# Turning attention's weighted sums back by transposing DMAs instead of TensorE

**Profiler page.** How to read it: one execution, slowest core, us unless ns; L and a number is a source line. 1 busy time by engine, 2 the same in 40 slices (tenths; PEclk the granted TensorE clock), 3 DMA queues, 4 the chain that set the end, 5 groups by cost and what they waited for, 6 DMA issues and landing times.

```text
span 660.1 us, 12945 instructions
## 1 busy us (share of the span) xinstructions
PE 650.6 (99%) x4218; PEld 608.8 (92%) x4218; DVE 468.3 (71%) x819; ACT 418.0 (63%) x884; POOL 285.6 (43%) x339
## 2 busy tenths in 40 slices
PE   8899999999999999999999999999999999999998
PEld 8799999999999999989999899999999999999986
DVE  7899999999999987864444765444543478767565
ACT  7788888888888787754444454355443347556554
POOL 3556666555566343265555555777754100000000
PEclk9999999999999999999999999999999999999999
DMA  5765544555553321011222222111221212222322
GB/s 138 178 157 142 128 124 120 132 143 150 145 136 102 90 96 49 17 49 65 71 76 80 67 71 71 65 65 65 64 65 33 67 46 65 65 65 64 129 81 95
DMA packets 36238, 59.85 MB, mean 91 GB/s; under 512 B 7968, under 2 KB 14336, under 8 KB 36192
## 3 DMA queue, kind: packets, MB, share of 16 engines
q1 hardware_dynamic: 35968, 59.03, 32.0%
q10 hardware_dynamic: 224, 0.23, 0.1%
HBM read 36.72 MB, written 4.62 MB: 63 GB/s over the span
## 4 chain that ended last, share of the span: by engine, by line
PE 90%; DVE 5%; DMA 2%; issue 2%; ACT 1%; SPq 0%; DVEq 0%; ACTq 0%
PE psum L1720 20%; PE psum L1690 16%; PE psum L1612 10%; PE psum L1578 10%; PE psum L1590 9%; PE psum L1652 9%; PE psum L1738 8%; PE psum L1553 3%; DMA rawA<-in_moe_w_in 2%; PE psum L1762 2%; PE psum L1623 2%; PE psum L1533 1%; DVE neg_max L1179 1%; DVE k_A L1419 1%; DVE x L1382 1%
## 5 line engine op out<-in xcount | busy, mean ns | idle before, releaser
L1190 DVE TENSOR_TENSOR probs_T_lo<-psum,probs_T_hi 128x384 fp32r<-128x384 f32 x192 | 97.4, 548 | 4.4 <-ACT probs_T_hi L789 4.4
L1179 DVE TENSOR_REDUCE neg_max<-psum 128x1 f32<-128x768 f32 x96 | 91.3, 952 | 9.1 <-PE psum L1578 6.1
L779 ACT ACTIVATE probs<-psum,neg_max 128x768 f32<-128x768 f32 x96 | 87.6, 913 | 5.3 <-DVE neg_max L1179 4.6
L1590 PE MATMUL psum<-identity,probs 128*128 128x128 f32 x576 | 79.4, 274 | 2.4 <-DVE probs_T_lo L1190 2.4
L1612 PE MATMUL psum<-probs_T_hi,v_parts 128*128 128x256 f32 x288 | 79.2, 305 | 0.0
L701 POOL TENSOR_TENSOR k_B<-rawB,q_B 128x512 fp32r<-128x512 f32 x32 | 42.4, 1325 | 70.2 <-ACT q_B L859 70.2
L1612 PE MATMUL psum<-probs_T_lo,v_parts 128*128 128x256 f32 x288 | 72.3, 281 | 0.0
L1578 PE MATMUL psum<-k_A,q_A 128*128 128x512 f32 x192 | 69.9, 367 | 0.9 <-issue 0.5
L1590 PEld LDWEIGHTS psum<-identity,probs 128*128 128x128 f32 x576 | 65.3, 140 | 3.8 <-issue 3.2
L1578 PE MATMUL psum<-k_B,q_B 80*128 80x512 f32 x192 | 60.7, 340 | 0.0
L789 ACT CAST probs_T_hi<-psum 128x384 fp32r<-128x384 f32 x96 | 46.0, 479 | 22.4 <-PE psum L1590 21.4
(11 more groups left out here) (232 smaller groups left out, 1867.5 us busy)
## 6 DMA issues: line engine op xcount, KB each, us to landing
rawB<-in_moe_w_ch SPq DMA_DIRECT2D x32, 256.0 KB, 2.6
k_A<-qk_hi SPq DMA_DIRECT2D x30, 192.0 KB, 4.3
rawA<-in_moe_w_ch SPq DMA_DIRECT2D x16, 256.0 KB, 3.0
qk_raw<-in_moe_w_ch SPq DMA_DIRECT2D x16, 256.0 KB, 3.2
rawA<-in_moe_w_in SPq DMA_DIRECT2D x16, 256.0 KB, 3.0
rawB<-in_moe_w_out SPq DMA_DIRECT2D x16, 256.0 KB, 2.7
qk_raw<-in_q SPq DMA_DIRECT2D x16, 192.0 KB, 3.2
v_raw<-in_v SPq DMA_DIRECT2D x16, 192.0 KB, 2.4
```

The source lines that it names most:

```text
L779: nc.scalar.activation(probs[s][:], psum[:, s * 2 * BANK:s * 2 * BANK + S], ACT.Exp, bias=neg_max[:, i % 4:i % 4 + 1], scale=1.0, accum_ou ...
L1179: nc.vector.tensor_reduce(neg_max[:, i % 4:i % 4 + 1], psum[:, s:s + S], AX.X, ALU.max, negate=True).then_inc(maxed, 1)
L1190: nc.vector.tensor_tensor(lo[:, t0:t1, cols], bank(b, (t1 - t0) * P).rearrange("p (t n) -> p t n", n=P), hi[:, t0:t1, cols].bitcast(F32), ...
L1590: last = nc.tensor.transpose(psum[:, at:at + P], probs[i % 2][:, t * P:(t + 1) * P], identity[:])
```

**Starting point.**

- median of 3 runs: 661.9 us
- the profiled execution's own time: 661.96 us
- its span in the trace: 660.1 us
- busy, of the span: TensorE / VectorE / ScalarE / GpSimd: 650.6 / 468.3 / 418.0 / 285.6 us
- granted TensorE clock: 1.00

**Task.**

```python
q_assign = np.argmax(np.einsum('bhsd,hcd->bhsc', q_n, c_n), axis=-1)   # rows and centroids of unit length
k_assign = np.argmax(np.einsum('bhsd,hcd->bhsc', k_n, c_n), axis=-1)
mask = q_assign[:, :, :, None] == k_assign[:, :, None, :]
scores = np.where(mask, scale * np.matmul(q, k.transpose(0, 1, 3, 2)), -1e9)   # 768 x 768, heads of 64
scores = scores - np.max(scores, axis=-1, keepdims=True)
attn = np.exp(scores)
attn = attn / (np.sum(attn, axis=-1, keepdims=True) + 1e-09)
x = np.matmul(attn, v)                       # heads joined: (2, 768, 512)
u = x + (x.transpose(0, 2, 1) @ U @ V).transpose(0, 2, 1)
y = u + np.maximum(u @ w_ch1, 0.0) @ w_ch2
...                                          # then a gated convolution block on y
```

**Modification.** TensorE no longer transposes the weighted sums. ScalarE writes each sum from PSUM as two planes of 16-bit halves of its floats; a transposing DMA, issued by SyncE between its other transfers, turns both planes; GpSimd joins the halves to floats by a copy, adds the two parts (before, VectorE's work) and multiplies by the inverse sums. The finishing of a sum on GpSimd stands behind the choice of cluster rows, up to a head later than before. VectorE chooses the rank one tile sooner, TensorE turns the cluster rows one tile sooner, and ScalarE takes them ahead of that tile's casts. TensorE's waits for the added parts become waits for ScalarE's copy. Buffers that the feed-forward stage uses later (`gate`, `conv_all`) hold the planes.

```diff
@@ SyncE
+            def turn_planes(h, m):
+                r = NT // 2 * h + m
+                sp.wait_ge(weighted_out, r + 1)
+                ...
+                if not (isinstance(h, int) and h == 0):
+                    sp.wait_ge(planes_joined, r - 2)
+                ...
+                sp.dma_start(turned_planes[m].rearrange("p h t n -> p (h t) n"),
+                             planes[m].rearrange("p h n -> p (h n)"), transpose=True).then_inc(planes_turned[m], 16)
...
-                for dst, src in (*high_parts(par), *low_rows(par)):
+                for i, (dst, src) in enumerate((*high_parts(par), *low_rows(par))):
                     sp.dma_start(dst.bitcast(F32), src.bitcast(F32)).then_inc(parts_moved[par], 16)
+                    if i in (1, 3) and not first:
+                        turn_planes(h - 2, i // 2)
...                                         (the cluster rows are stored and loaded)
+                if not first:
+                    turn_planes(h - 2, 2)
@@ GpSimd
-            def normalize(g, par, b, m):
+            def finish(g, par, b, m):
                 h = 2 * g + par
                 r = NT // 2 * h + m
-                pool.wait_ge(parts_added, r + 1)
+                pool.wait_ge(planes_turned[m], 16 * h + 16)
                 pool.wait_ge(sums_guarded, 2 * h + 2)
                 ...
-                                   both_parts[(NT // 2 * par + m) % 2][:],
+                pool.tensor_copy(joined_planes, turned_planes[m].rearrange("p h t n -> p t n h")
+                                 ).then_inc(planes_joined, 1)
+                pool.wait_ge(planes_joined, r + 1)
+                pool.tensor_tensor(both_parts[:], joined_parts[:, :, 0:D], joined_parts[:, :, D:P], ALU.add
+                                   ).then_inc(parts_added, 1)
+                pool.wait_ge(parts_added, r + 1)
+                pool.tensor_tensor(x[:, b, 2 * m:2 * m + 2, bass.ds((h - b * H) * D, D)], both_parts[:],
                                    inv_sum[par][:, 2 * m:2 * m + 2].unsqueeze(2).broadcast_to([P, 2, D]),
                                    ALU.mult).then_inc(pair_done, 1)
...
+            def pair_of_heads(g, b, b_ahead, last=False):
+                choose(2 * g, after=None if b_ahead is None else lambda: finish_rest(g - 2, 1, b_ahead))
                 low_qk(g, 1)
                 if not last:
                     scale_qk(g + 1, 0)
-                normalize(g - 1, 0, b, 1)
                 split_v(g, 0)
-                normalize(g - 1, 0, b, 2)
-                choose(2 * g + 1)
-                normalize(g - 1, 1, b, 0)
+                finish(g - 1, 0, b, 0)
+                choose(2 * g + 1, after=lambda: finish_rest(g - 1, 0, b))     # finish of m = 1 and 2
                 if not last:
                     low_qk(g + 1, 0)
                     scale_qk(g + 1, 1)
-                normalize(g - 1, 1, b, 1)
                 split_v(g, 1)
-                normalize(g - 1, 1, b, 2)
+                finish(g - 1, 1, b, 0)
@@ ScalarE
             def take_weighted(h, par, m):
-                nc.scalar.copy(weighted_T[:], bank(pair_bank(par, m), PAIR)).then_inc(weighted_out, 1)
+                ...
+                    act.wait_ge(planes_turned[m], 16 * h)
+                nc.scalar.copy(planes[m], bank(pair_bank(par, m), PAIR).bitcast(U16).rearrange("p (n h) -> p h n", h=2)
+                               ).then_inc(weighted_out, 1)
...
+                    if prep and j == 7:
+                        take_clusters(g + 1, par)
                     if not (last and j > 5):
                         high_probs(n, i, NT // 2 * h + j // 2)
-                    if prep and j == 7:
-                        take_clusters(g + 1, par)
@@ VectorE
-            def add_parts(h, par, m):
...
-                    if j == 5:
-                        add_parts(h, par, 0)
-                    if prep and j == 6:
+                    if prep and j == 5:
                         choose_rank(h + 2)
...
-                    if j in (6, 8):
-                        add_parts(h, par, (j - 4) // 2)
@@ TensorE
-            def turn_back(h, par, m):
-                pe.wait_ge(weighted_out, NT // 2 * h + m + 1)
-                for t in range(2):
-                    last = nc.tensor.transpose(bank(pair_bank(par, m))[:, PAIR + t * P:PAIR + (t + 1) * P],
-                                               weighted_T[:, t * P:(t + 1) * P], identity[:])
-                last.then_inc(turned_back, 1)
...
                     if j == 6:
                         weigh(h, par, 2, 0)
-                        turn_back(h, par, 1)
-                    if j == 7:
                         if prep:
                             turn_clusters(h + 2, par)
+                    if j == 7:
                         weigh(h, par, 2, 1)
```

More of the change, by code:

```diff
@@ L29 @@
 BF16 = mybir.dt.bfloat16
+U16 = mybir.dt.uint16
 ALU = mybir.AluOpType
@@ L120, in build @@
         v_parts = [sb(f"v_parts{i}", [P, NT, 2, D], F32R) for i in range(2)]
-        weighted_T = sb("weighted_T", [P, PAIR])
+        joined_flat = sb("joined_parts", [P, PAIR])
         row_sum = [sb(f"row_sum{i}", [P, NT]) for i in range(2)]
@@ L124, in build @@
         inv_sum = [sb(f"inv_sum{i}", [P, NT]) for i in range(2)]
-        both_parts = [sb(f"both_parts{i}", [P, 2, D]) for i in range(2)]
+        both_parts = sb("both_parts", [P, 2, D])
         x = sb("x", [P, B, NT, DM])
@@ L197, in build @@
         gate = sb("gate", [P, S])
+        planes = [gate[:, i * PAIR:(i + 1) * PAIR].bitcast(U16).rearrange("p (h n) -> p h n", h=2)
+                  for i in range(NT // 2)]
+        turned_planes = [conv_all[:, i * PAIR:(i + 1) * PAIR].bitcast(U16).rearrange("p (h t n) -> p h t n", h=2, t=2)
+                         for i in range(NT // 2)]
+        joined_planes = joined_flat[:].bitcast(U16).rearrange("p (t n h) -> p t n h", t=2, h=2)
+        joined_parts = joined_flat[:].rearrange("p (t n) -> p t n", t=2)
         gated = qk_scaled
@@ L250, in build @@
         weighted_out = sem("weighted_out")
-        turned_back = sem("turned_back")
+        planes_turned = [sem(f"planes_turned_{i}") for i in range(NT // 2)]
+        planes_joined = sem("planes_joined")
         parts_added = sem("parts_added")
@@ L430, in load_v @@
                 sp.dma_start(v_raw[par][:], v_heads[h]).then_inc(v_loaded[par], 16)
+            def turn_planes(h, m):
+                r = NT // 2 * h + m
+                sp.wait_ge(weighted_out, r + 1)
+                sp.sem_inc(passed_sp, 1)
+                if not (isinstance(h, int) and h == 0):
+                    sp.wait_ge(planes_joined, r - 2)
+                sp.sem_inc(passed_sp, 1)
+                sp.dma_start(turned_planes[m].rearrange("p h t n -> p (h t) n"),
+                             planes[m].rearrange("p h n -> p (h n)"), transpose=True).then_inc(planes_turned[m], 16)
             def head(g, par, first=False, last=False):
@@ L476, in _ @@
                 sp.dma_start(V_raw[i * R:(i + 1) * R, :], V).then_inc(mix_loaded, 16)
-            with sp.Fori(1, NH // 2 - 1) as g:
+            head(1, 0)
+            head(1, 1)
+            with sp.Fori(2, NH // 2 - 1) as g:
                 head(g, 0)
@@ L523, in _ @@
             load_pair(1)
+            for h in (NH - 2, NH - 1):
+                for m in range(NT // 2):
+                    turn_planes(h, m)
             for q in range(1, NQ):
@@ L577, in low_qk, with choose @@
                                    ALU.subtract).then_inc(qk_split, 1)
-            def choose(h):
+            def choose(h, after=None):
                 pool.wait_ge(best_marked, h + 1)
@@ L594, in choose @@
                                    ALU.is_equal).then_inc(clusters, 1)
-            def normalize(g, par, b, m):
+                if after:
+                    after()
+            def finish(g, par, b, m):
                 h = 2 * g + par
                 r = NT // 2 * h + m
-                pool.wait_ge(parts_added, r + 1)
+                pool.wait_ge(planes_turned[m], 16 * h + 16)
                 pool.wait_ge(sums_guarded, 2 * h + 2)
                 pool.sem_inc(passed_pool, 1)
-                pool.tensor_tensor(x[:, b, 2 * m:2 * m + 2, bass.ds((h - b * H) * D, D)],
-                                   both_parts[(NT // 2 * par + m) % 2][:],
+                pool.tensor_copy(joined_planes, turned_planes[m].rearrange("p h t n -> p t n h")
[5 more added lines that the diff above has]
+                pool.tensor_tensor(x[:, b, 2 * m:2 * m + 2, bass.ds((h - b * H) * D, D)], both_parts[:],
                                    inv_sum[par][:, 2 * m:2 * m + 2].unsqueeze(2).broadcast_to([P, 2, D]),
@@ L617, in split_v, with finish_rest @@
                                    ALU.subtract).then_inc(v_split, 1)
-            def pair_of_heads(g, b, last=False):
-                choose(2 * g)
-                normalize(g - 1, 0, b, 0)
+            def finish_rest(g, par, b):
+                finish(g, par, b, 1)
```

(35 more changed lines are left out.)

**Estimate beforehand.** TensorE sets the pace before; GpSimd becomes the limit over most of its span. At 14.7 us a head instead of about 14.5, 15 heads lose 3 us, plus nothing to 1 us behind the last: 665 us expected, between 650 and 684.

**After the run.** New time over old: 1.0204, so slower.

The changed kernel takes 675.76 us, the median of four runs (673.18 to 677.55), against 661.81 us for the kernel before on the same chip: 1.0204 times, 95% interval 1.0175 to 1.0233, or 14 us slower. The profiled execution took 677.55 us.

The account below looks back on a forecast made before the run.

Parts of the forecast that it names:

- the transposes behind the last head: Behind the last head, copy, addition and multiplication stand ahead of the mixing; the transposing DMAs there add nothing to 1 us.
- TensorE's gain: Attention stage: dropping two transposes for each of 48 weighted sums saves TensorE about 0.22 us each, 10.6 us in all.
- GpSimd as the new limit: Attention heads: three dependent operations cost GpSimd 4.3 to 6.0 us more a head, needing 13.8 to 16.0 against TensorE's 13.8.
- the 0.6 to 1.2 us that were allowed: Estimated time of GpSimd's joining copy of 512 strided elements, set against 0.502 us for a plain copy of 384.
- the forecast's own sum: GpSimd's time a head: 8.4 us of work, 4.3 to 6.0 added, gaps of 0.6, waiting 0.5 to 1.0: 13.8 to 16.0.
- that case: Strongest way to a faster kernel: copy at 0.6 us, GpSimd just keeps up, transposes' 10 us come back almost whole: 652 us.
- The transposes' own cost: Transposing DMAs have a head's time to land, except behind the last head, where nothing to 1 us is added.
- the midpoint of 0.9 us for the copy: With GpSimd's joining copy at 0.9 us, a head takes 14.7 us instead of about 14.5.
- the 3 us that were forecast: Loss over 15 heads at 14.7 us each instead of about 14.5, with GpSimd as the limit.

**Why the prediction was right in its range and incomplete in its cause.**

**Main cause.** The change is slower because the three transposing DMAs of a head hold SyncE's in-order queue for 1.20 us each, ahead of and between the transfers that the next head waits for. With each transpose replaced by a plain copy of the same 128 KB (the sums stay unturned), which holds the queue for 0.48 us, the kernel took 663.4 us instead of 675.8; with the same copy cut into three pieces, 1.82 us in the queue, it took 691.7 us, although the DMA engines were then less busy (0.56 of the time against 0.67 with transposes), and the other transfers landed at most 0.1 us later with transposes than with plain copies (the store of the cluster rows 2.6 us after its issue against 2.8).

**How it costs time.** Before, SyncE waited 46.9 us in 14 heads for the cluster rows (the rows that let a query see only keys of its centroid) that it had to store, so it had 3.3 us a head to spare there, and 2.2 more in its wait for the parts of v. Three transposes take 3.6 us a head. After, SyncE never waits for the rows: in one head they were ready at 129.25 us and their store began at 132.06. From the end of ScalarE's cast of the rows to the issue of the load that brings them back went 2.06 us before, 4.22 with the change, 3.58 with plain copies and 4.91 with the copy in three pieces (means of 14 heads); a head took 14.61, 15.30, 14.62 and 16.35 us. TensorE then waits for the rows to come back (7.8 us in six heads), and behind four of its standstills it ran at the 1.2 GHz level for some microseconds (granted clock 0.50 from 76 to 80 us); behind the longest, 2.24 us, it did not. Between 30 and 240 us it stood idle for 10.0 us, 9.3 more than before, and the mean clock of 0.96 is worth another 8.4 us (210 x 0.04): 17.7 us lost against some 9 us won in that stretch.

**The part behind the heads.** The two profiled executions differ by 15.6 us. Of these, 9.7 lie ahead of the last cast of cluster rows and 5.9 behind it (433.2 us from there to the end before, 439.1 after), where the last head still runs and the sums of the last two heads are turned. The forecast gave the transposes behind the last head nothing to 1 us. With GpSimd's work reduced that part took 434.4 us, and 434.9 with small copies in place of the transposes, so both have a share in it; how it is divided was not taken apart.

**TensorE's gain: right.** The forecast gave each of the 48 sums 0.22 us of TensorE, 0.66 us a head. With small copies instead of the transposes and a single operation on GpSimd a head took 13.95 us instead of 14.61, exactly that, and the kernel 654.5 instead of 662.2 us (its sums are neither turned nor added). The gain exists; the change paid more than it for the new route.

**GpSimd as the new limit: only partly.** The forecast made GpSimd's copy, addition and multiplication the reason for a slower kernel. The joining copy took 0.669 us and the addition 0.457, and GpSimd stood idle for 0.20 us for each sum between the three operations; the copy is near the low end of the 0.6 to 1.2 us that were allowed, where the forecast itself said that GpSimd just keeps up. Put into the forecast's own sum (8.4 us of GpSimd's work a head, three times 1.33 more, 1.1 to 1.6 of gaps and waits), they give GpSimd 13.5 to 14.0 us a head beside 13.8 for TensorE: a faster kernel, near the 652 us that the forecast gave for that case. With those operations reduced to one, as before, and the transposes kept, the kernel took 668.5 us: 7 us of the loss, not all. With the transposes replaced by small copies and GpSimd's work kept, it took 658.4 us, faster than before. So GpSimd costs 4 us (658.4 against 654.5, without transposes) to 7 us (with them), and alone would have left a gain.

**The transposes' own cost: the step that failed, and the luck.** The forecast said that the transposing DMAs have a head's time to land, and put no price on them but for the last head. They do land in time: 2.8 us after their issue in the median of all 48, 2.4 for the plain copy. What was not priced is the queue that issues them. Small copies of 16 rows in place of the transposes are worth 17 us (675.8 against 658.4): 12 go with transposing instead of copying, and 5 with a copy of full size instead of 16 rows, which does not hold the queue longer. That the kernel came out slower, and inside the range of 650 to 684 us, was therefore luck: the midpoint of 0.9 us for the copy was too high and made GpSimd the limit, and the larger cause, SyncE's queue, was missing. The loss of 14 us is also more than four times the 3 us that were forecast.

**The order in the queue.** With the second transpose of each head moved behind the cluster rows the kernel took 673.7 us, 2 us less, though 6 to 12 us less had been expected of it. The place of one transfer mattered little; the time that all of them take in the queue did.

**What stays open.** Whether the transposes' additional small packets (34080 under 512 bytes against 8736 with plain copies) have a share in those 12 us was not separated by a run; on a straight line between the two plain copies, time in the queue would account for about 15, and the other transfers landed at most 0.1 us later next to the transposes. Why the copy of full size costs 5 us more than one of 16 rows, at no longer issue (0.48 and 0.55 us), was not tried; traffic ahead of the cluster rows is only the likely reason (the 192 KB parts landed after 3.9 us instead of 3.3, the store of the rows after 2.8 instead of 2.5). Nor were the transposes issued from another engine's queue, which would have tried the main cause most directly.

**What to carry to other kernels.**

Moving work from a full engine to a DMA moves it to the queue that issues the DMA as well: price each transfer by its time in that queue, and see how long the queue waits today for the thing that the critical engine needs next. Here the queue waited 3.3 us a head for that thing and 2.2 us for another, and three issues of 1.2 us with their waits took nearly all of it. A short wait of TensorE can cost more than itself: the clock fell at four of seven standstills, worth some 8 us beside the 9.3 us of standing still, so a late buffer is to be priced with the slow microseconds that may follow.

**What the runs showed of the hardware.**

A transposing DMA of 128 rows of 1 KB, from SBUF to SBUF, landed nearly as fast as a plain copy of the same bytes (2.8 against 2.4 us after the issue, medians of 48; 3.0 us both between 60 and 120 us), but held SyncE's queue for 1.20 us instead of 0.48. The Trainium skill says under "Advanced Engine Details and Errata", X-Bar Transpose (TRN2), that transposing DMAs are as fast as regular ones; these landing times agree with that to within 0.4 us, and that section does not speak of the issue.

GpSimd's copy of 512 half-words that reads with a step of 512 bytes took 0.669 us, 1.31 ns for each; its plain cast of 384 floats took 0.502 us, also 1.31 ns. The Trainium skill, "GPSIMD Engine Reference", Performance pitfalls for Q7 kernels, gives reads with a step over 8 bytes about half as much time again for each element. These two times show no such surcharge, but they differ in type, and no run made the same copy with a small step, so the rule is neither shown nor refuted here.
